# Attention's turned blocks and scores in four runs per pair of heads, and half of the first mix inside the last two pairs

**Trace summary.** The page is one execution under the profiler, slowest core; times in us unless marked ns, Lnnn a source line. Parts: engine busy times, 40 slices in busy tenths (PEclk is TensorE's granted clock), DMA queues, the critical chain, the costliest instruction groups (busy, mean ns, idle before and its releaser), DMA issues.

```text
span 843.8 us, 14155 instructions
## 1 busy us (share of the span) xinstructions
PE 810.8 (96%) x4848; PEld 738.9 (88%) x4848; DVE 350.7 (42%) x688; ACT 264.6 (31%) x661; POOL 266.8 (32%) x199
## 2 busy tenths in 40 slices
PE   6999999996899999999999999999999999999998
PEld 5777777774889898989898988999999999999998
DVE  6546655555545454545557172230222312132220
ACT  5766666673332323232311422220201102010110
POOL 5467756552534434344445880000000000000000
PEclk9999999998899999999999999999999999999999
DMA  6544454421200000000003400000000000000001
GB/s 216 171 128 131 158 167 133 143 88 43 85 0 1 0 0 0 0 0 0 0 0 149 150 1 0 0 1 1 38 0 37 0 37 0 0 37 0 37 0 37
DMA packets 25811, 41.99 MB, mean 50 GB/s; under 512 B 3649, under 2 KB 14657, under 8 KB 25793
## 3 DMA queue, kind: packets, MB, share of 16 engines
q1 hardware_dynamic: 25792, 41.77, 14.9%
HBM read 36.97 MB, written 4.79 MB: 49 GB/s over the span
## 4 chain that ended last, share of the span: by engine, by line
PE 89%; DVE 6%; issue 2%; ACT 1%; DMA 0%; DVEq 0%; POOL 0%; ACTq 0%; SPq 0%; POOLq 0%
PE PS L344 70%; PE PS L362 7%; PE PS L379 4%; PE PS L415 3%; PE PS L401 3%; DVE NMAX L579 1%; DVE XSL L749 1%; PE PS L514 1%; DVE XSH L747 1%; DMA QR<-in_qT 0%; DVE RA L714 0%; ACT PR L833 0%; DVE XU L622 0%; DVE TURNED L598 0%; PE PS L389 0%
## 5 line engine op out<-in xcount | busy, mean ns | idle before, releaser
L946 ACT ACTIVATE HH<-PS 128x384 fp32r<-128x384 f32 x72 | 35.4, 492 | 239.1 <-PE PS L344 239.1
L579 DVE TENSOR_REDUCE NMAX<-PS 128x1 f32<-128x64 f32 (+2 forms) x144 | 68.2, 482 | 80.4 <-PE PS L362 79.3
L344 PE MATMUL PS<-UH,C_HI 128*128 128x384 f32 x288 | 96.2, 334 | 0.0
L344 PE MATMUL PS<-UL,C_HI 128*128 128x384 f32 x288 | 96.2, 334 | 0.0
L344 PE MATMUL PS<-UH,C_LO 128*128 128x384 f32 x288 | 96.2, 334 | 0.0
L344 PE MATMUL PS<-HH,C_LO 128*128 128x384 f32 x288 | 96.2, 334 | 0.0
L344 PE MATMUL PS<-HH,C_HI 128*128 128x384 f32 x288 | 96.2, 334 | 0.0
L344 PE MATMUL PS<-HL,C_HI 128*128 128x384 f32 x288 | 96.2, 334 | 0.0
L799 DVE SCALAR_TENSOR_TENSOR HL<-PS,HH 128x384 fp32r<-128x384 f32 x72 | 40.1, 558 | 120.1 <-ACT HH L946 120.1
L833 ACT ACTIVATE PR<-PS,NMAX 128x64 f32<-128x64 f32 (+2 forms) x144 | 76.3, 535 | 14.3 <-DVE NMAX L579 14.2
L856 ACT COPY PT<-PS 128x512 f32<-128x512 f32 (+3 forms) x128 | 61.3, 493 | 48.7 <-PE PS L379 48.7
(11 more groups left out here) (106 smaller groups left out, 1764.5 us busy)
## 6 DMA issues: line engine op xcount, KB each, us to landing
QR<-in_qT SPq DMA_DIRECT2D x16, 576.0 KB, 5.0
C_RAW<-in_w_c SPq DMA_DIRECT2D x2, 3072.0 KB, 10.6
KR<-in_kT SPq DMA_DIRECT2D x16, 288.0 KB, 3.9
SPREAD<-inverse SPq DMA_DIRECT2D x32, 144.0 KB, 3.0
VB<-in_v SPq DMA_DIRECT2D x16, 256.0 KB, 2.7
out<-XU SPq DMA_DIRECT2D x5, 768.0 KB, 3.2
WKR_RAW<-in_w_kr SPq DMA_DIRECT2D x8, 384.0 KB, 3.5
WV_RAW<-in_w_v SPq DMA_DIRECT2D x8, 256.0 KB, 4.0
```

Of the source, the lines that this page charges most:

```text
L344: last = nc.tensor.matmul(o, a, b, start=start and i == 0, stop=stop and i == n - 1)
L579: nc.vector.tensor_reduce(NMAX[:, j:j + 1], scores_of(s, j), AX_X if width(j) <= 512 else mybir.AxisListType.XY, ALU.max, negate=True).the ...
L946: nc.scalar.activation(HH[:, f, :], PS[:, f % 3, 0:TILE], ACT.Relu).then_inc(h_hi, 1)
```

**Timings so far.**

| | us |
| --- | --- |
| median of 3 runs | 845.78 (844.96 to 846.36) |
| the profiled execution, its own time | 845.61 |
| span of its profile | 843.8 |
| TensorE matmuls busy in the span | 810.8 (96%) |
| VectorE / ScalarE / GpSimd busy | 350.7 / 264.6 / 266.8 |
| the stretch from 35 to 217 us, nearly all of attention | 182.0, TensorE busy 162.3, granted clock 0.98 |
| the stretch from 300 to 843 us, MoE and mixer | 543.0, TensorE busy 539.5, granted clock 1.00 |

**Reference program.**

```python
# attention: q, k, v are (4, 8, 576, 64)
scores = scale * np.matmul(q, k.transpose(0, 1, 3, 2))
scores = np.where(block_i >= block_j, scores, -1e9)      # blocks of 64 positions
attn = np.exp(scores - np.max(scores, axis=-1, keepdims=True))
attn = attn / (np.sum(attn, axis=-1, keepdims=True) + 1e-09)
x = np.matmul(attn, v)                                   # heads joined: (4, 576, 512)
# first MoE layer; x_prev is x one position earlier
xk = mu_k * x + (1.0 - mu_k) * x_prev
xr = mu_r * x + (1.0 - mu_r) * x_prev
k = np.maximum(xk @ w_k, 0.0)
x = (1.0 / (1.0 + np.exp(-(xr @ w_r)))) * (k * k @ w_v)
# second layer
u = x + (np.maximum(x.transpose(0, 2, 1) @ w_tok1, 0.0) @ w_tok2).transpose(0, 2, 1)
out = u + np.maximum(u @ w_ch1, 0.0) @ w_ch2
```

**Modification.** The eight groups of turned blocks of a pair and the nine of scores of the next are issued in four runs: turns 0, 1 and scores 0 to 3; turns 2, 3 and scores 4, 5; turns 4, 5 and scores 6, 7; turns 6, 7 and scores 8. `weigh_back` of the pair before follows the first run, `turn_inverses` the second, `weigh_front` the fourth; the turned inverses go to another PSUM bank, and it is now `weigh_front` that waits for their copy. ScalarE's and VectorE's orders follow, and VectorE's casts of the queries and of the weights move. Keys, queries and values change places in SBUF so that the first four mixes of the first tile can be written while attention runs: mixes 0 and 1 in the step of the last pair but one, 2 and 3 in that of the last, 4 to 7 after it. The function `mix` moves up with its text unchanged; its old copy and blank lines are left out of the diff.

```diff
GROUPS = ((0, 1), (2, 3), (4,), (5,), (6,), (7,), (8,), (8,))
-FOLLOWING = ((0, 1), (2, 3), (4,), (5,), (6,), (7,), (), (8,))
 def program(nc, qT, kT, v, mu_k, mu_r, w_kr, w_v, w_t1, w_t2, w_c1, w_c2, const, out):
@@ -122,16 +121,16 @@
         PT = at("PT", TOK + 12800, [28 * P])
-        SPREAD = [at("SPREAD0", TOK + 27136, [S]), at("SPREAD1", P3 + 5120, [S])]
-        VB = at("VB", P3, [2, NCH, P])
-        QH = at("QH", R, [2, NB, 2, BLOCK], F32R)
-        QL = at("QL", R + 9216, [2, NB, 2, BLOCK], F32R)
-        KH = at("KH", R + 18432, [2, S], F32R)
-        KL = at("KL", P3 + 7424, [2, S], F32R)
-        KR = at("KR", P3 + 12032, [2, S])
-        QR = at("QR", P3 + 16640, [2, NB, 2, BLOCK])
+        SPREAD = [at("SPREAD0", TOK + 27136, [S]), at("SPREAD1", R + 21504, [S])]
+        VB = at("VB", P3 + 30720, [2, NCH, P])
+        KR = at("KR", R, [2, S])
+        KH = at("KH", R + 6144, [2, S], F32R)
+        QR = at("QR", R + 12288, [2, NB, 2, BLOCK])
+        QH = at("QH", P3, [2, NB, 2, BLOCK], F32R)
+        QL = at("QL", P3 + 9216, [2, NB, 2, BLOCK], F32R)
+        KL = at("KL", P3 + 18432, [2, S], F32R)
         o = R + 143360
         IDF = at("IDF", o, [P])
@@ -385,15 +384,15 @@
                 pair = it * 2 + s
                 pe.wait_ge(rinv_done, pair + 1)
-                pe.wait_ge(x_back_done, pair - 1 + XB_FREE)
-                nc.tensor.matmul(PS[0:NB, 7, 2 * P:3 * P], RINV[:, s, 0:NB], IDF[:, :], start=True, stop=True).then_inc(rinv_turned, 1)
+                pe.wait_ge(x_front_done, pair * 3 + XF_FREE)
+                nc.tensor.matmul(PS[0:NB, 6, 3 * P:4 * P], RINV[:, s, 0:NB], IDF[:, :], start=True, stop=True).then_inc(rinv_turned, 1)
             def weigh_front(it, s):
                 pair = it * 2 + s
                 pe.wait_ge(v_in[s], it * 32 + 32)
-                pe.wait_ge(x_front_done, pair * 3 + XF_FREE)
+                pe.wait_ge(rinv_kept, pair + 1)
                 pe.wait_ge(pt_ready, turn_count(it, s, 3) + 1 + PT_FREE)
                 for b in range(3):
                     turned = PT[:, 6 * P * b:4 * P * b + 6 * P].rearrange("p (j h q) -> p j h q", h=2, q=BLOCK)
@@ -419,17 +418,16 @@
             def step(it, s, before, more):
-                for g in range(8):
-                    turn(it, s, g)
-                    for j in FOLLOWING[g] if more else ():
+                for gs, js in (((0, 1), (0, 1, 2, 3)), ((2, 3), (4, 5)), ((4, 5), (6, 7)), ((6, 7), (8,))):
+                    for g in gs:
+                        turn(it, s, g)
+                    for j in js if more else ():
                         scores(*ahead(it, s, 1), j)
-                    if g == 2:
+                    if gs[0] == 0 and before:
+                        weigh_back(*before)
+                    if gs[0] == 2:
                         turn_inverses(it, s)
-                    if g == 3 and before:
-                        pe.wait_ge(rinv_kept, it * 2 + s + 1)
-                        weigh_back(*before)
-                    if g == 5:
-                        weigh_front(it, s)
+                weigh_front(it, s)
             pe.sem_inc(t_ready, T_FREE)
             pe.sem_inc(pv_done, PV_FREE)
@@ -595,7 +593,7 @@
                 dve.wait_ge(rinv_turned, n)
                 if later(it) or s:
                     dve.wait_ge(inverse_out, n * 16 - 16)
-                nc.vector.tensor_copy(TURNED[0:NB, :], PS[0:NB, 7, 2 * P:3 * P]).then_inc(rinv_kept, 1)
+                nc.vector.tensor_copy(TURNED[0:NB, :], PS[0:NB, 6, 3 * P:4 * P]).then_inc(rinv_kept, 1)
             def place_of(it):
@@ -640,22 +638,47 @@
                     ws = bass.ds(it * n, n)
                     nc.vector.tensor_copy(hi[:, ws], raw[:, ws]).then_inc(wb_hi, 1)
+            def mix(t, js=range(8)):
+                for j in js:
+                    c, z = j % CD, j // CD
+                    n = t * 8 + j
+                    if j < 2:
+                        if later(t):
+                            dve.wait_ge(k_sq, t * NF1)
+                            dve.wait_ge(k_lo, t * NF1)
+                    else:
+                        dve.wait_ge(mixed, n - 1)
+                        dve.wait_ge(x_lo, n - 1)
+                    xc = xu(t, c * XC, XC).rearrange("p (h n) -> p h n", h=2)
+                    ra = RA[:, j % 2, :].rearrange("p (h n) -> p h n", h=2)
+                    rb = RB[:, j % 2, :].rearrange("p (h n) -> p h n", h=2)
+                    nc.vector.tensor_scalar(ra, xc[:, :, 1:GUARD], MU[:, z, c:c + 1], None, ALU.mult).then_inc(mu_x, 1)
+                    dve.wait_ge(mu_x, n + 1)
+                    nc.vector.scalar_tensor_tensor(out=rb, in0=xc[:, :, 0:HT], scalar=OMU[:, z, c:c + 1], in1=ra,
+                                                   op0=ALU.mult, op1=ALU.add).then_inc(mixed, 1)
             def step(it, s, before, more, casts):
                 nxt, then = ahead(it, s, 1), ahead(it, s, 2)
                 for j in range(NB):
                     if more:
                         maximum(*nxt, j)
-                    if casts and j in (1, 3):
-                        queries_hi(*then, j // 2)
-                    if j == 2:
+                    if j == 3:
                         inverse_sums(it, s)
-                    if j == 3 and before:
-                        keep_front(*before)
-                    if j == 4:
+                        if before:
+                            keep_front(*before)
+                    if casts and j in (3, 5):
+                        queries_hi(*then, j // 2 - 1)
+                    if j == 5:
                         keep_inverses(it, s)
                     if j == 6 and before:
                         keep_back(*before)
-                if s:
+                    if not more and j in (3, 6):
+                        mix(0, [j // 3 + 1])
+                    if more and not casts and j in (5, 7):
+                        mix(0, [j // 2 - 2])
+                if s == 0:
                     weights_hi(it)
             ox = XU[:, :].rearrange("p (t c h n) -> p t c h n", t=TILES, c=CD, h=2)
@@ -682,40 +705,17 @@
             dve.sem_inc(x_front_done, XF_FREE)
             dve.sem_inc(x_back_done, XB_FREE)
             step(0, 0, None, True, True)
+            dve.wait_ge(mu_in, 32)
+            nc.vector.tensor_scalar(OMU[:, :, :], MU[:, :, :], -1.0, 1.0, ALU.mult, ALU.add).then_inc(omu_ready, 1)
             with dve.Fori(0, PAIRS // 2 - 2) as it:
                 step(it, 1, (it, 0), True, True)
                 step(it + 1, 0, (it, 1), True, True)
             step(PAIRS // 2 - 2, 1, (PAIRS // 2 - 2, 0), True, True)
+            dve.wait_ge(omu_ready, 1)
+            dve.wait_ge(x_front_done, 24 + XF_FREE)
+            dve.wait_ge(x_back_done, 8 + XB_FREE)
             step(PAIRS // 2 - 1, 0, (PAIRS // 2 - 2, 1), True, False)
             step(PAIRS // 2 - 1, 1, (PAIRS // 2 - 1, 0), False, False)
-            dve.wait_ge(mu_in, 32)
-            dve.wait_ge(x_front_done, 24 + XF_FREE)
-            dve.wait_ge(x_back_done, 8 + XB_FREE)
-            nc.vector.tensor_scalar(OMU[:, :, :], MU[:, :, :], -1.0, 1.0, ALU.mult, ALU.add).then_inc(omu_ready, 1)
-            dve.wait_ge(omu_ready, 1)
...
             def squares(t):
                 for f in range(NF1):
                     n = t * NF1 + f
@@ -751,9 +751,9 @@
             dve.sem_inc(k_relu, K_FREE)
             dve.sem_inc(gated, G_FREE)
             dve.sem_inc(a_lo, A_FREE)
-            mix(0)
             keep_front(PAIRS // 2 - 1, 1)
             keep_back(PAIRS // 2 - 1, 1)
+            mix(0, range(4, 8))
             dve.wait_ge(x_front_done, 3 * PAIRS + XF_FREE)
             dve.wait_ge(x_back_done, PAIRS + XB_FREE)
             with dve.Fori(0, TILES - 1) as t:
@@ -860,6 +860,8 @@
                 for j in js:
                     n = t * 8 + j
                     act.wait_ge(mixed, n + 1)
+                    if j == 0 and not later(t):
+                        act.wait_ge(key_lo, PAIRS - 1)
                     if j == 0 and later(t):
                         act.wait_ge(k_ready, t * NF1)
                     if j == CD and later(t):
@@ -868,17 +870,19 @@
             def step(it, s, more):
-                for g in range(8):
-                    if g < 7:
-                        keep_turned(it, s, g + 1)
-                    elif more:
-                        keep_turned(*ahead(it, s, 1), 0)
-                    if more:
-                        for j in FOLLOWING[g + 1] if g == 6 else () if g == 7 else FOLLOWING[g]:
-                            exponentials(*ahead(it, s, 1), j)
-                    else:
-                        mixed_hi(0, [g])
+                last = isinstance(it, int) and it == PAIRS // 2 - 1
+                for js, gs in (((0, 1, 2, 3), (2, 3)), ((4, 5), (4, 5)), ((6, 7), (6, 7)), ((8,), (0, 1))):
+                    for j in js if more else ():
+                        exponentials(*ahead(it, s, 1), j)
```

(20 more changed lines are left out.)

**Outcome.** Faster: a run takes 2.7% less time than it did.

The changed kernel takes 822.25 us (median of 4 runs, 821.42 to 823.19) against 845.37 us (843.90 to 846.36); the ratio is 0.9728, with a 95% interval of 0.9708 to 0.9748. It is 23 us faster; 26 were forecast. The profiled execution took 823.19 us, the longest of the four, and its span is 821.2 us.

What follows compares the result with a forecast made beforehand. Up to the MoE layer TensorE's own stream was taken to bound the kernel; 18 us from the steps and about 8 us net from the last pair and after make 26 us, 845.8 - 26 = 820 us, range 812 to 831.

Steps and rivals of the forecast that it cites:

- the wait for the copied inverses: TensorE's stop ahead of `weigh_back` for VectorE's copy, about 0.54 us per pair; predicted to go.
- the wait for an exponential: TensorE's stop ahead of scores, 0.29 us per pair; predicted to go too, with four groups of scores and a `weigh_back` between.
- The step: Attention steps of the pairs: two TensorE stops and costly turn-to-score changes go, 1.2 us per pair, 18 us over 15 steps.
- passages: Changes from turned blocks to scores on TensorE: four of eight per pair go, saving 0.4 us.
- The waits' term: TensorE's two stops per pair, 0.54 us ahead of `weigh_back` and 0.29 us ahead of scores, both removed.
- The last pair: From the final pair's first turn to the first MoE matmul: about 12 us in place of 21.6, two mixes being out.
- Behind the last pair: Start of the MoE layer: VectorE's four mixes ahead of the first squares hold TensorE back some 2 us.
- The sum: Whole kernel: 18 us from the steps plus 8 us net at the end of attention, 26 us gained.
- The way to the other side: Every step: later query casts make low queries late, TensorE waits some 1.5 us more per pair, 848 us; slower: chance 0.03.

**Why the prediction was right, and where its terms were not.**

**The main cause.** The kernel is 23 us faster because TensorE weighs the values with the turned blocks (`weigh_front`, `weigh_back`) at other places in its order, so that it no longer stops twice in each pair of heads. With this part alone put into the kernel before (everything else left, the eight groups too) the kernel took 823.5 us, 22 us less than before, and its step fell from 12.27 us on average to 10.89. That the turned blocks and the scores alternate in four runs instead of eight does nothing: with eight groups again the changed kernel took 823.0 us, and its step is 10.91 us against 10.93. Nor do the early mixes as they stand: with all eight mixes late it took 821.4 us.

**Both waits go: right, one of them for a wrong reason.** The prediction took the wait for the copied inverses away because `weigh_back` no longer depends on it, and that is what happened. When TensorE was made to wait for that copy again, now with nothing between the turned inverses and `weigh_back`, the kernel took 862.7 us. Of the wait for an exponential the prediction said that four groups of scores and a `weigh_back` now lie between the exponential and its reader. That is not so. The reader is the third group of scores of the next pair, which reuses the PSUM bank of the pair's ninth group and so waits for that group's exponential. Before, its chain in one step is this (TensorE's `weigh_front`, the ninth scores, their maximum, their exponential, the reader, then the copied inverses and `weigh_back`):

```profile
133.15 1.52 PE L401 MATMUL PS<-PT,VB 128*64 128x384 f32 x12
...
135.12 0.38 PE L362 MATMUL PS<-KH,QH 128*128 128x288 f32 x1
...
136.19 0.76 DVE L579 TENSOR_REDUCE NMAX<-PS 128x1 f32<-128x576 f32 x1 [2.25 <-PE PS L362]
...
137.06 0.74 ACT L833 ACTIVATE PR<-PS,NMAX 128x576 f32<-128x576 f32 x1 [0.35 <-DVE NMAX L579]
...
137.95 0.36 PE L362 MATMUL PS<-KH,QH 128*128 128x192 f32 x1 [0.33 <-ACT PR L833]
...
141.21 0.27 DVE L598 COPY TURNED<-PS 9x128 f32<-9x128 f32 x1
...
141.70 1.64 PE L415 MATMUL PS<-PT,VB 128*64 128x192 f32 x20 [0.67 <-DVE TURNED L598]
```

`weigh_front` lies ahead of the ninth scores, where it covers nothing, and the exponential of 137.06 ends just ahead of its reader, which stood waiting for it. In the changed kernel (L361 scores, L400 `weigh_front`, L414 `weigh_back`) the ninth scores come first and `weigh_front` behind them:

```profile
133.71 0.38 PE L361 MATMUL PS<-KH,QH 128*128 128x288 f32 x1
...
134.67 1.52 PE L400 MATMUL PS<-PT,VB 128*64 128x384 f32 x12
134.78 0.76 DVE L577 TENSOR_REDUCE NMAX<-PS 128x1 f32<-128x576 f32 x1 [0.55 <-PE PS L361]
...
135.57 0.76 ACT L833 ACTIVATE PR<-PS,NMAX 128x576 f32<-128x576 f32 x1
...
137.45 0.30 PE L361 MATMUL PS<-KH,QH 128*128 128x192 f32 x1
...
138.29 1.64 PE L414 MATMUL PS<-PT,VB 128*64 128x192 f32 x20
```

Now the exponential starts at 135.57 and takes 0.76 us, and its reader comes at 137.45, over a microsecond after its end. The 1.5 us of weighing fill the time of the maximum and the exponential. The kernel with only the weighing moved shows that it is this and not the four runs. The two moves, of `weigh_back` and of `weigh_front`, were not run apart; that each took its own wait away is read from these rows.

**The step: 18 us were forecast, 1.23 us in each of 15 steps, from 0.83 us of waits and 0.4 us of passages.** A passage is the change from turned blocks to scores. That term is wrong in whole. There were seven of them and not eight (the seventh of the eight turned groups has no scores behind it), so three go and not four. And the first pass of scores behind a turned block does start its successor 0.1 us late, but blocks in one long group cost as much more, and the two orders take 2.23 and 2.22 us over the same work. The error lay in reading one distance between rows as a cost of the passage, without laying the whole stretch beside another order. The waits' term was too small. The idle time that the profile shows before an instruction begins where the modelled end of the one ahead lies, and in a full stream an instruction hands over before that: in the rows below a turn of 0.62 us is followed after 0.37 us. Before the change, a turn of four blocks and the stopped scores behind it:

```profile
136.99 0.62 PE L379 MATMUL PS<-IDF,PR 128*128 128x128 f32 x4
137.95 0.36 PE L362 MATMUL PS<-KH,QH 128*128 128x192 f32 x1 [0.33 <-ACT PR L833]
```

Start to start it is 0.96 us, with 0.33 us of idle shown. The same two instructions in the kernel with eight groups, which doesn't stop there, are 0.37 us apart:

```profile
125.45 0.62 PE L378 MATMUL PS<-IDF,PR 128*128 128x128 f32 x4
125.82 0.33 PE L361 MATMUL PS<-KH,QH 128*128 128x192 f32 x1
```

So that stop costs 0.59 us. At `weigh_back` less is hidden. Before the change the scores ahead of it start at 140.26 and it starts at 141.70:

```profile
140.26 0.42 PE L362 MATMUL PS<-KH,QH 128*128 128x384 f32 x1
```

That is 1.44 us. The kernel with eight groups goes on to its next instruction after 0.70 us:

```profile
118.44 0.42 PE L361 MATMUL PS<-KH,QH 128*128 128x384 f32 x1
...
119.14 0.39 PE L388 MATMUL PS<-IDF,RINV 128*9 128x128 f32 x2
```

So this stop costs 0.74 us, with 0.67 of idle shown. Over two steps the four waits show 1.66 us of idle and cost 2.32 us by this measure, and the two steps became 2.68 us shorter (24.54 less 21.86); what the remaining 0.36 us are stays open. The two errors nearly cancel, 1.34 us a step instead of 1.23, and that is luck.

The first and the last steps gain less (they take 11.36 and 11.42 us in the changed kernel), so that from the first `weigh_front` to that of the last pair but one the gain is 17.3 us (171.16 less 153.90), and by the first turn of the last pair 16.5 us. The changed kernel's profiled run also started its first scores 1.2 us later than the run before (9.21 against 7.97 us). Three kernels whose code is the changed kernel's up to the last two pairs started them at 7.9, 7.9 and 8.5 us, so this is no work of the change; the one of them that has the early mixes too and started at 7.9 had gained 17.9 us by the same turn.

The Trainium skill says in "Perfetto Trace Analysis", section "Identifying the Most-Contended Engine", that the matmul busy share is no good measure of how near a kernel is to its limit, since matmuls are pipelined. The traces agree: between 110 and 190 us TensorE is 93% busy before the change, and a step then took 11% less time (10.93 us instead of 12.27).

**The last pair: about 12 us in place of 21.6 were forecast, 11.2 measured.** The size is right. The reason given, that two mixes are out of that step and four behind it, is right only in part: with all eight mixes late it still takes 12.7 us. Four kernels split the 10.4 us. With the weighing moved alone the last pair takes 19.3 us: the mixes start 1.3 us earlier in it (5.4 us behind the pair's first turn, 6.7 before), and the last `weigh_back` takes 1.57 us at the full clock where it took 2.53. With all mixes late, their casts one by one between ScalarE's copies, but the last weights cast a step earlier, it takes 15.9 us; with the casts in twos behind the copies 12.7 us, since the last copy then stands behind four casts and not six; and with two mixes made in the pair ahead and four behind, the changed kernel, 11.2 us. The step from 19.3 to 15.9 us had no run of its own, but the traces account for its 3.45 us. In the slower kernel VectorE casts the last weights and computes the factors 1 - mu ahead of the first mix, which therefore starts 1.3 us later (5.37 against 4.08 us behind the first turn), and that mix runs beside GpSimd's low half of those weights and takes 3.13 us instead of 0.97.

**Behind the last pair 2 us were forecast as given back, and it was 4.3.** The prediction saw VectorE's four mixes ahead of the first squares. It missed that the scaling of the last pair's values stands ahead of those and waits 3.15 us for the inverses' way through DRAM, and that TensorE, after standing still for 3.06 us, goes on at a granted clock of 0.59 for the next 4.2 us, most of whose passes take 0.53 us instead of 0.34. With two of the mixes ahead of that scaling the wait and the fall of the clock there were gone, and the kernel took 818.6 us, 3.6 less; from the first MoE matmul to the end it took 4.9 us less.

**The sum.** 18 + 8 = 26 us were forecast; it is 16.5 us up to the last pair, 10.4 in it, and 4.3 back in the MoE layer, 22.6 us of the span. So the last pair and what follows it brought 6.1 us where 8 were forecast.

**The way to the other side** was that the casts of the queries, which come later on VectorE, make the low halves of the queries late, 1.5 us in every pair, 848 us in all. The sum does not come out: 1.5 us in 15 steps are 22.5 us, less than the gain of 26, and give 842 us. It did not happen: in the steps TensorE never waits for them. GpSimd ends the low queries at 134.83 us, and the first scores that need them start at 136.75, with 1.9 us to spare, where the kernel before had 5.3 (130.80 and 136.13).

**What to carry to other kernels.**

Where two streams of work are interleaved on the engine that sets the time, look for what depends on nothing new (here the weighing of the values) and put it right behind the instruction whose result has the longest way over the other engines; how finely the streams alternate may not matter at all. Price a stop of TensorE by the distance of two starts, against the same pair of instructions where it doesn't stop, and not by the idle time shown: here a step lost 1.34 us where 0.83 us of idle was shown. Work moved ahead of a stage can come to nothing when an engine's queue in that stage is closed by something slow, as here by a wait of 3.15 us for a DMA: look at what stands first in each queue.

**What the runs showed of the hardware.**

The granted clock of TensorE fell after some waits of 1.9 to 3.1 us and not after others of the same length. After 2.77 us of idle the changed kernel's last `weigh_front` took 1.52 us; in the kernel with mixes 4 and 5 ahead of the scaling, after the same 2.77 us, it took 2.36. In the kernel that waits for the inverses again, `weigh_back` took 1.64 us after a wait of 2.15 us and 3.04 us after one of 1.98. Groups within one clock took the time of one of two levels, 1.2 or 2.4 GHz: eight blocks 2.07 or 1.06 us, and passes of 384 columns start 0.32 or 0.17 us apart. The Trainium skill, "TensorE: Matmul & The Clock Gate", section "What's actually happening", says that the clock has just these two levels and goes by how busy the array was; the two levels are as the traces show, and in attention and the first MoE tile the lower one came only behind waits.

VectorE's multiplication of a mix (128x384) takes 0.41 us alone, 1.06 us where GpSimd is in a low half at the same time and 1.67 us beside the low half of the weights. In these rows it ends 0.2 us after GpSimd's instruction does, whatever its own length: at 209.71 and 205.16 us in the kernel before, where GpSimd's end at 209.50 and 204.94. The Trainium skill, "SBUF — State Buffer", section "SBUF: two separate sides", states that the two engines share one pair of ports, which an instruction of GpSimd, or one of VectorE in a mode with two ports or with two inputs in SBUF, holds to its end while the other engine stands still. That fits these times; no run here took GpSimd's work away to show it, nor does a trace show in which mode this multiplication runs.
